# Probabilities of an attention made with the keys on the partitions, by a second product, in place of transposing them

### Which function is being tuned?

```python
def _attn_ref(q, k, v):                       # batch 4, heads 8, positions 576, width 64, all float32
    scores = scale * np.matmul(q, k.transpose(0, 1, 3, 2))
    mask = block_i >= block_j                 # blocks of 64 positions: causal by block
    scores = np.where(mask, scores, -1000000000.0)
    scores = scores - np.max(scores, axis=-1, keepdims=True)
    attn = np.exp(scores)
    attn = attn / (np.sum(attn, axis=-1, keepdims=True) + 1e-09)
    return np.matmul(attn, v)

x = attention(q, k, v)                        # as 2304 tokens x 512
h = max(x @ w1, x @ w2, x @ w3)               # 512 -> 768
y = h @ w_out                                 # 768 -> 512
h2 = y @ w_in; out = (h2 * cos(h2)) @ w_out2  # 512 -> 2048 -> 512
```

### What was edited?

The scores are made twice. A first product, of the high parts alone and with the queries on the partitions (tiles of 128 queries, moved by 64), serves only for the maxima. These are transposed, copied by ScalarE and put by DMA as a row into the tile `q_lm`. A second pair of products makes the scores with the keys on the partitions: (k low over k high) with (q high over q high), then (k high, with a row of ones and rows of the mask) with (q low, with the row of negated maxima and rows that mark the blocks). ScalarE takes exp twice, once into `pt_h` (float32r) and once in place in PSUM, and VectorE subtracts. The tile of v gets a column of ones between its high and low parts, so that the product with the values gives the sums as row 64; the product with the values is now three passes (high v and high p, low v and high p, high v and low p) of 65, 64 and 65 output rows in place of two of 128. The sums go by DMA to 64 partitions, their inverses through DRAM to all. The high parts of q and k are copied within SBUF by DMA. The walk is one period longer.

```diff
-ROWS = [P, P, P, P, S - 4 * P]
-KEYS = [P * (t + 1) for t in range(4)] + [S]
+PAD = P // 2
+TILE_Q = [P * t - PAD for t in range(S // P + 1)]
+NT = len(TILE_Q)
+SEEN = [P * t + PAD for t in range(NT)]
+KEYS = [P, P, P, P, S - 4 * P]
-SCORES = {"A": (0, 1), "C": (3,), "D": (2, 4)}
+SCORES = {"1": (1, 2), "0": (3, 0), "4": (4,)}
+PARTS = [(1, P, P), (1, CUT, S - CUT), (3, 3 * P, S - 3 * P), (0, 0, CUT), (0, CUT, S - CUT), (4, 4 * P, S - 4 * P),
+         (2, CUT, S - CUT)]
+STEPS = {True: {"1": (0, 2), "2": (2, 4), "3": (4, 6), "4": (6, 7)}, False: {"1": (1, 3), "3": (4, 6), "4": (6, 7)}}
+VALUES = {"A": (3, 0), "B": (4, 1, 6, 2, 5)}
-LAG = {"tA": 1, "tB0": 1, "tB1": 1, "tB2": 1, "vA": 1, "vB": 1, "inv": 1, "inv_out": 1, "inv_in": 1, "take": 1,
-       "norm": 2, "norm_low": 2, "split": -1, "load": -2, "load_v": -1}
-PE_PERIOD = ["sA", "tA", "sC", "tB0", "G2", "tB1", "sD", "tB2", "G1", "vA", "vB", "G3"]
-DVE_PERIOD = ["inv", "sA", "tA", "sC", "tB0", "norm", "G2", "tB1", "sD", "tB2", "split", "norm_low", "G1", "W1", "take", "W2", "G3"]
-ACT_PERIOD = ["tA", "eA", "tB0", "eC", "G2", "tB1", "norm", "split", "W2", "tB2", "eD", "W1", "G1", "take", "split_v", "G3"]
+LAG = {"x1": 1, "x2": 1, "x3": 1, "x4": 1, "vA": 2, "vB": 2, "take": 2, "sum": 2, "inv": 2, "inv_out": 2, "inv_in": 2,
+       "norm": 3, "norm_high": 3, "norm_low": 3, "split": -1, "load": -1, "load_v": -1}
+PE_PERIOD = ["vA", "vB", "s1", "s0", "x1", "x2", "G1", "s4", "x3", "G3", "x4", "m", "G2"]
+DVE_PERIOD = ["s1", "s0", "x1", "x2", "G1", "s4", "x3", "norm", "G3", "x4", "inv", "norm_low", "low", "G2", "W1", "W2"]
+ACT_PERIOD = ["W1", "take", "x1", "x2", "G1", "x3", "G3", "x4", "m", "norm_high", "split", "G2", "W2", "split_v"]
+SP_PERIOD = ["copy", "load", "sum", "load_v", "G1", "G3", "m", "inv_out", "inv_in", "G2", "W1"]
-G_SLOTS = [3, 2, 3, 2, 3, 2, 3, 2, 1] + [4, 3, 2, 3, 2, 3, 2, 2] + [6, 6, 5, 6, 5, 6, 5, 5] + [6, 6, 5, 6, 5, 6, 5, 4, 4]
+G_SLOTS = [2, 2, 2, 2, 2, 2, 2, 2, 2, 2, 2] + [3, 3, 3, 3, 2, 3, 3, 2] + [5, 6, 5, 6, 5, 6, 5, 6] + [5, 6, 5, 6, 5, 6, 5, 6]
-assert N_PERIODS == N_MAIN + 2
+assert N_PERIODS == N_MAIN + 3
...
             def scores(n, s):
...
-                for t in SCORES[s]:
-                    last = scores_of(t, q_s[:, n % 2, P * t:P * t + ROWS[t]], k_h[:, n % 2, :], k_l[:, n % 2, :])
+                for t in tiles(n, s):
+                    at = 0
+                    while at < SEEN[t]:
+                        n_c = min(SEEN[t] - at, BANK - (S_AT[t] + at) % BANK)
+                        last = mm(S_ps[:, S_AT[t] + at:S_AT[t] + at + n_c], q_hm[:, n % 2, P * t:P * (t + 1)],
+                                  k_hm[:, n % 3, at:at + n_c], start=True, stop=True)
+                        at += n_c
...
+            def maxima(n):
+                pe.wait_ge(maxed["4"], n + 1)
+                nc.tensor.transpose(S_ps[0:NT, M_AT:M_AT + P], neg_max[:, 0:NT], ident[:]).then_inc(m_turned, 1)
+
+            def turned_scores(n, s):
+                if s == "1":
+                    pe.wait_ge(qk_copied[n % 2], 48 * (n // 2 + 1))
+                    pe.wait_ge(q_low, n + 1)
+                    pe.wait_ge(k_low, n + 1)
+                    pe.wait_ge(m_loaded[n % 2], 16 * (n // 2 + 1))
...
-                for j, t in TURNS[s]:
-                    last = nc.tensor.transpose(T_ps[0:ROWS[j], at:at + ROWS[t]],
-                                               prob[0:ROWS[t], n % 2, P_AT[t] + P * j:P_AT[t] + P * j + ROWS[j]],
-                                               ident[0:ROWS[t], 0:ROWS[t]])
-                    at += ROWS[t]
+                for j, q0, m in runs:
+                    keys, o = slice(P * j, P * (j + 1)), T_ps[:, at:at + m]
+                    mm(o, k_lh[:, n % 3, keys], q_hh[:, n % 2, q0:q0 + m], start=True, stop=False)
+                    last = mm(o, k_hm[:, n % 3, keys], q_lm[:, n % 3, PAD + q0:PAD + q0 + m], start=False, stop=True)
+                    at += m
                 last.then_inc(turned[s], 1)
 
             def values(n, s):
...
-                for j, c0, q0, m in VALUES[s]:
-                    for pt in (pt_h, pt_l):
-                        last = mm(O_ps[:, O_AT + q0:O_AT + q0 + m],
-                                  v_s[0:ROWS[j], n % 2, j, :, :].rearrange("p a d -> p (a d)"), pt[0:ROWS[j], c0:c0 + m],
-                                  start=j == 0 and pt is pt_h, stop=j == VALUES[s][-1][0] and pt is pt_l)
+                for i in VALUES[s]:
...
+                    mm(O_ps[0:D + 1, o:o + m], v_t[0:r, 0:D + 1], high, start=first, stop=False)
+                    mm(O_ps[0:D, o:o + m], v_t[0:r, D + 1:], high, start=False, stop=False)
+                    last = mm(O_ps[0:D + 1, o:o + m], v_t[0:r, 0:D + 1], low, start=False, stop=end)
...
# VectorE, before the early phase
+            for tile in (q_lm, q_hm, k_hm):
+                last = V.memset(tile[D:P, :, :].bitcast(F32), 0.0)
+            V.memset(v_s[:, :, :, D:D + 1].bitcast(F32), 1.0)
+            V.memset(k_hm[0:D, :, S:].bitcast(F32), 0.0)
+            V.memset(k_lh[:, :, S:].bitcast(F32), 0.0)
+            V.memset(q_hm[0:D, :, 0:PAD].bitcast(F32), 0.0)
...
+            dve.wait_ge(ident_in_sem, 16)
...
# VectorE
-            def take(n):
-                dve.wait_ge(x_lower, n + 1)
...
+            def normalise(n):
+                half, q0, pair = D * (n % 2), first_query(n), n // 2
+                dve.wait_ge(inv_loaded[n % 2], 16 * (n // 2 + 1))
...
+                V.tensor_tensor(x_f[half:half + D, pair % 2, q0:], o_f[0:D, n % 2, q0:], inv_b[0:D, q0:],
+                                ALU.mult).then_inc(x_normed, 1)
...
# ScalarE
             def exps(n, s):
...
-                for t in SCORES[s]:
-                    last = A(prob[0:ROWS[t], n % 2, P_AT[t]:P_AT[t] + KEYS[t]], scores_at(t, KEYS[t]), ACT.Exp,
-                             bias=neg_max[0:ROWS[t], t:t + 1], accum_out=row_sum[0:ROWS[t], n % 2, t:t + 1])
+                bank, at = step_at(n, s)
+                A(pt_h[:, at], T_ps[:, bank], ACT.Exp)
+                A(T_ps[:, bank], T_ps[:, bank], ACT.Exp).then_inc(exped[s], 1)
```

More of the change, by code:

```diff
@@ L20 @@
 SCALE = D ** -0.5
+MARKS = S // 64 - 1
 MASKED = -float(2 ** 30)
 BANK = 512
-ROWS = [P, P, P, P, S - 4 * P]
-KEYS = [P * (t + 1) for t in range(4)] + [S]
-P_AT = [sum(KEYS[:t]) for t in range(NT)]
-P_COLS = sum(KEYS)
+PAD = P // 2
[3 more added lines that the diff above has]
+KEYS = [P, P, P, P, S - 4 * P]
 CUT = 2 * P
@@ L46, in wholes @@
     return max(0, n + 1 - H)
-SCORES = {"A": (0, 1), "C": (3,), "D": (2, 4)}
[L51 to L70, removed]
+SCORES = {"1": (1, 2), "0": (3, 0), "4": (4,)}
+S_AT = {1: BANK, 2: BANK + SEEN[1], 3: 0, 0: SEEN[3], 4: 0}
+M_AT = BANK + P
+PARTS = [(1, P, P), (1, CUT, S - CUT), (3, 3 * P, S - 3 * P), (0, 0, CUT), (0, CUT, S - CUT), (4, 4 * P, S - 4 * P),
+         (2, CUT, S - CUT)]
+PT_AT = [sum(p[2] for p in PARTS[:i]) for i in range(len(PARTS) + 1)]
+PT_COLS = PT_AT[-1]
+STEPS = {True: {"1": (0, 2), "2": (2, 4), "3": (4, 6), "4": (6, 7)}, False: {"1": (1, 3), "3": (4, 6), "4": (6, 7)}}
+T_BANK = {True: {"1": 0, "2": 1, "3": 0, "4": 1}, False: {"1": 1, "3": 0, "4": 1}}
+VALUES = {"A": (3, 0), "B": (4, 1, 6, 2, 5)}
+E_TILES = (0, 1)
+E_KEYS = [P, 2 * P]
+E_AT = [0, P]
+E_TURNS = [(0, 0), (0, 1), (1, 1)]
+E_COLS = 3 * P
+E_VALUES = [(0, 0, 0, CUT), (1, CUT, P, P)]
 O_AT = 256
@@ L191, in walk @@
             item = n - LAG.get(name, 0)
-            if 0 <= item < N_MAIN and (whole(item) or name not in ("sA", "eA", "tA", "vA")):
-                if name not in ("load", "load_v", "split") or item >= FIRST_ITEM[name]:
+            if 0 <= item < N_MAIN and (whole(item) or name not in ("x2", "vA")):
+                if item >= FIRST_ITEM.get(name, 0):
                     step(name, item)
-FIRST_ITEM = {"load": 2, "load_v": 1, "split": 1}
+FIRST_ITEM = {"load": 2, "load_v": 1, "split": 1, "low": 1, "copy": 1}
 def program(nc, qT, kT, v, w1, w2, w3, w_out, w_in, w_out2, ident_in, y_d, out):
@@ L257, in program @@
         ve_raw = sb("ve_raw", [P, H, 2, 2, D], at=ve_at)
[L259 to L265, removed]
+        prob = sb("prob", [P, 2, 2 * E_COLS])
+        assert place[0] <= att_at
+        q_hm = sb("q_hm", [P, 2, PAD + S], F32R, at=att_at)
+        k_hm = sb("k_hm", [P, 3, S + PAD], F32R)
+        q_hh = sb("q_hh", [P, 2, S], F32R)
+        q_at = place[0]
+        q_lm = sb("q_lm", [P, 3, PAD + S], F32R)
+        k_at = place[0]
+        k_lh = sb("k_lh", [P, 3, S + PAD], F32R)
+        after = place[0]
+        q_raw = sb("q_raw", [P, 3, PAD + S], at=q_at)
+        k_raw = sb("k_raw", [P, 3, S + PAD], at=k_at)
+        assert place[0] == after
+        v_s = sb("v_s", [P, 2, NT, 2 * D + 1], F32R)
+        v_raw = sb("v_raw", [P, 2, NT, D])
         pt_h = sb("pt_h", [P, PT_COLS], F32R)
         pt_l = sb("pt_l", [P, PT_COLS], F32R)
-        x_low_t = sb("x_low_t", [P, S])
-        x_low = x_low_t[0:D, :]
-        inv_t = x_low_t[D:D + NT, 0:2 * P].rearrange("p (a b) -> p a b", a=2)
```

(159 more changed lines are left out.)

204 lines of the change are left out of this document (91 added, 113 removed).

### Where does the old version spend its time?

How to read it: one execution, slowest core, us unless ns; L and a number is a source line. 1 busy time by engine, 2 the same in 40 slices (tenths; PEclk the granted TensorE clock), 3 DMA queues, 4 the chain that set the end, 5 groups by cost and what they waited for, 6 DMA issues and landing times.

```text
span 985.7 us, 16516 instructions
## 1 busy us (share of the span) xinstructions
PE 960.0 (97%) x5826; PEld 871.5 (88%) x5826; DVE 577.2 (59%) x1181; ACT 583.5 (59%) x1319; POOL 141.1 (14%) x137
## 2 busy tenths in 40 slices
PE   8999999999999999999999999999999999999998
PEld 7877788888999988989999999999999999999996
DVE  6788656764545544545410158857657567576564
ACT  4677757764555555555422258866656666566565
POOL 2133212321121212212124400000000000000000
PEclk6699999999999999999999999999999999999999
DMA  9332322332121212121050042010010010100000
GB/s 251 78 120 77 87 82 73 81 81 85 37 79 55 73 49 72 51 58 53 13 196 27 31 144 84 1 65 1 1 64 0 10 54 0 64 0 0 32 1 33
DMA packets 61361, 58.17 MB, mean 59 GB/s; under 512 B 26192, under 2 KB 45424, under 8 KB 61296
## 3 DMA queue, kind: packets, MB, share of 16 engines
q1 hardware_dynamic: 59040, 56.73, 19.7%
q10 hardware_dynamic: 2256, 0.59, 0.3%
HBM read 47.78 MB, written 9.52 MB: 58 GB/s over the span
## 4 chain that ended last, share of the span: by engine, by line
PE 84%; ACT 7%; DVE 5%; issue 3%; POOL 1%; POOLq 0%; ACTq 0%
PE M_ps L675 8%; PE M_ps L676 7%; PE M_ps L677 7%; PE T_ps L630 6%; PE O_ps L648 5%; PE S_ps L752 4%; PE S_ps L751 4%; PE S_ps L750 4%; PE S_ps L539 3%; PE O_ps L728 3%; PE O_ps L726 3%; PE O_ps L727 3%; PE M_ps L728 3%; PE M_ps L726 3%; PE M_ps L727 3%
## 5 line engine op out<-in xcount | busy, mean ns | idle before, releaser
L675 PE MATMUL M_ps<-x,w_h 128*128 128x288 f32 (+2 forms) x576 | 179.1, 311 | 6.2 <-DVE x L891 6.2
L676 PE MATMUL M_ps<-x,w_l 128*128 128x288 f32 (+2 forms) x576 | 171.6, 298 | 0.0
L677 PE MATMUL M_ps<-x,w_h 128*128 128x288 f32 (+2 forms) x576 | 171.6, 298 | 0.0
L675 PEld LDWEIGHTS M_ps<-x,w_h 128*128 128x128 f32 x576 | 110.0, 191 | 9.5 <-DVE x L891 6.9
L676 PEld LDWEIGHTS M_ps<-x,w_l 128*128 128x128 f32 x576 | 110.3, 191 | 0.0
L677 PEld LDWEIGHTS M_ps<-x,w_h 128*128 128x128 f32 x576 | 110.2, 191 | 0.0
L1220 ACT ACTIVATE away<-rest 128x384 f32<-128x384 f32 x96 | 50.6, 528 | 98.9 <-DVE rest L973 98.9
L865 DVE TENSOR_TENSOR pt_l<-T_ps,pt_h 128x384 fp32r<-128x384 f32 (+2 forms) x120 | 69.0, 575 | 62.4 <-ACT pt_h L1135 62.3
L1135 ACT ACTIVATE pt_h<-T_ps 128x384 fp32r<-128x384 f32 (+2 forms) x120 | 60.8, 506 | 53.3 <-PE T_ps L630 50.0
L1119 ACT ACTIVATE prob<-S_ps,neg_max 128x512 f32<-128x512 f32 (+4 forms) x144 | 83.0, 583 | 15.0 <-DVE neg_max L850 15.0
L850 DVE TENSOR_REDUCE neg_max<-S_ps 128x1 f32<-128x512 f32 (+4 forms) x144 | 74.8, 553 | 22.0 <-PE S_ps L543 16.9
(11 more groups left out here) (145 smaller groups left out, 2368.8 us busy)
## 6 DMA issues: line engine op xcount, KB each, us to landing
k_raw<-kT SPq DMA_DIRECT2D x64, 144.0 KB, 2.9
q_raw<-qT SPq DMA_DIRECT2D x48, 144.0 KB, 2.8
w_raw<-w SPq DMA_DIRECT2D x18, 256.0 KB, 5.7
y_raw<-y_d SPq DMA_DIRECT2D x6, 768.0 KB, 4.7
out<-o_out SPq DMA_DIRECT2D x18, 256.0 KB, 2.1
v_raw<-v SPq DMA_DIRECT2D x32, 128.0 KB, 2.8
win_raw<-w_in SPq DMA_DIRECT2D x16, 256.0 KB, 6.4
w_raw<-w_out SPq DMA_DIRECT2D x16, 256.0 KB, 5.7
```

The lines of the kernel that those rows point to most:

```text
L675: mm(o, w_h, x_h, start=k == 0, stop=False)
L676: mm(o, w_l, x_h, start=False, stop=False)
L677: last = mm(o, w_h, x_l, start=False, stop=k == KM - 1)
```

### How long did it take before?

| | before |
|---|---|
| median of 3 runs | 986.08 us (985.34 to 987.57) |
| the profiled execution: its own time / its span | 987.51 us / 985.7 us |
| TensorE matmuls busy | 960.0 us (97%), 5826 matmuls |
| VectorE / ScalarE busy | 577.2 us (59%) / 583.5 us (59%) |
| GpSimd busy | 141.1 us (14%) |
| granted clock, mean | 0.979 |

### Faster or slower?

New time over old: 0.960, so faster.

The changed kernel takes 947.07 us against 986.13 us, a ratio of 0.960 (95% interval 0.9581 to 0.9619): 39.1 us less, 18 us more than forecast, and below the forecast range.

A forecast was written before the change was run, and what follows sets the result against it. The prediction took TensorE to set the time through batches 2 and 3, with VectorE and ScalarE limiting the early gain. 18 us late plus 7 early minus 4 at the start gave 21 us less: 965 us, range 953 to 984.

The forecast's parts named there:

- The late 16 heads: Heads of batches 2 and 3, where TensorE sets the time: its saving was counted in full, 18 us.
- The term per head: TensorE's time for one whole head falls from about 6.3 to 5.2 us, 1.1 us less.
- The early half: Early stretch, 60 to 200 us: shorter periods meet VectorE and ScalarE, so 7 us of about 15 is credited.
- The start: VectorE clears some 5,100 columns more before the first low halves, adding 4 us.
- The slower way: Chain from maxima to subtraction outlasts periods with few groups, costing 2 us in 17 early periods: 1,006 us; slower 0.12.

### Why was the prediction wrong?

The change makes the kernel 39.1 us faster (986.13 to 947.07 us, ratio 0.960); the forecast was 21 us, 965 us with a range of 953 to 984. The direction and the mechanism, TensorE's time for one head, were right; the sum missed one term altogether and undersized another.

**Main cause.** TensorE needs less time for the attention. The product from which the maxima are taken is one pass of high parts, 1,600 columns, with the mask in extra rows of the same product, where the scores before had two passes of 1,856 columns and four mask products. Taken from the start of each product to the start of the next, a whole head's scores went from 2.2 to 0.85 us, 38.5 us over all heads. The scores with keys on rows in place of the transposes gave another 19.9 us (a whole head 2.4 to 1.8 us), and the third pass over the values took 20.7 us (2.0 to 2.5 us). The kernel before with only its scores cut to one pass, without mask, kept its transposes and took 963.75 us, 22.4 us less; of TensorE's time that this saved, the mask products are about a sixth (0.17 of 1.1 us in a whole head). So more than half of the measured gain comes without touching the transposes. What dropping them gave (19.9 us) the third pass over the values took back (20.7 us); leaving that pass out of the changed kernel made it about 18 us faster (928.42 us).

**The late 16 heads, forecast 18 us, measured 37.5 us.** This is the step that failed. Here count TensorE's time for these heads and the groups of batches 1 to 3.
- The term per head was undersized: 6.3 to 5.2 us was read from the timeline of one period, 6.62 to 5.15 us were measured as means, 1.47 us instead of 1.1 for each head, 23.5 us instead of 18. Nearly all of the gap is on the side of before. Its scores were scaled by columns from two of five tiles, 1,984 columns with their mask product in 1.04 us; the other three, again 1,984 columns, took 1.18 us (312.46 to 313.06 and 313.35 to 313.93 us in the same period). The transposes took 2.4 us and not 2.3, since they cost more than the four that were read: where blocks of 128 and of 64 partitions alternate the next product mostly starts 0.20 us later instead of 0.11. The side of after was right within 0.1 us.
- There was no term for the projection groups (the products of the first feed-forward layer). They had the same matmuls before and after, so they were taken as constant, but in batches 1 to 3 they took 245.8 us before and 231.8 us after, 14 us less. This is the larger of the two misses, and the stretch from which the late half was judged, 400 to 560 us, holds none of it at the boundaries. The kernel before stopped TensorE three times for the last head pair of a batch (1.8 to 2.4 us), and behind the last two its clock was 0.50 for 3.4 us, with starts 0.24 instead of 0.13 us apart. The changed kernel walks one period longer and has its groups placed so that the pair is ready. That this is the schedule and not the new scores was shown by moving two groups in the kernel before: no other edit, 977.37 us, 8.8 us less, the groups of batches 1 to 3 9.7 us less and the first heads 2.4 us more. The reverse edit in the changed kernel, two groups earlier, brought two stops back but no slow clock, and cost only 1 us in all (948.20 us). Of the 4 us that the moved groups leave, 1.7 us is one wait for the low half of h, which the kernel before has with its groups moved too and the changed kernel has not. The other 2 us stand at the first product of a group behind the attention's products, where the next often starts 0.21 to 0.24 us later instead of 0.13: 46 times in the kernel before with its groups moved, 28 times in the changed one. No run tried either of these.

**The two together.** One pass and moved groups in the kernel before gave 954.14 us, 33.1 us less, against 31.2 us as the sum of the two alone. They carry most of the 39.1 us. From there to the changed kernel it is 7.1 us: by TensorE's time 24.2 us less for the step that replaces the transposes, 6.4 us less for the scores (1,600 columns for 1,856), 3.7 us less in the groups, 19.4 us more for the values and 6.2 us for the later start, 8.7 us less in all by this count (8.5 us by the spans).

**The early half, forecast 7 us of 15, measured about 9 us.** That TensorE's savings are in part taken back there was right. The first 16 heads saved 14.3 us, but the groups of batch 0 took 5.4 us more. The waits of TensorE in the changed kernel are for maxima (3.4 and 2.3 us), for the split of q (3.0 us) and for the low halves of the probabilities (3.2 us). The clock was 0.50 until 51.9 us, and 0.51 again for 3.4 us at 69 and at 96 us, as the busy times of these three stretches of the changed kernel show (clock third from the end); before, it was full from 43.0 us on through this stretch. From the first score of head 0 on, that is 15.2 us at half clock up to 200 us, against 4.5 us before; by an estimate from this, up to 5 us of TensorE's work is lost in the early half.

```profile
43.50:51.90 8.40, 7.55 (x32) 6.93 (x33) 4.20 (x10) 4.62 (x11) 0.50 (x1) 0.50 0.06 13
68.90:72.30 3.40, 3.40 (x16) 3.32 (x17) 1.94 (x7) 3.35 (x9) 0.68 (x1) 0.51 0.02 3
96.30:99.70 3.40, 3.40 (x17) 3.23 (x16) 1.84 (x7) 2.07 (x5) 0.00 (x0) 0.51 0.36 90
```

Both experiments that cut only TensorE's work say the same: with the scores in one pass the late 16 heads kept 1.17 us each, the early ones 0.68 us each, and the groups lost 6.2 us; without the third pass the late ones kept 0.74 us each, the early ones 0.40. Which of the waits starts the chain was not tried.

**The start, forecast 4 us against, measured 5.0 us at the first score and 6.0 us in the whole kernel.** VectorE's clearing ahead of the first low half (three operations of 1.66, 1.12 and 1.66 us and small ones) delays the first product of the early phase from 6.48 to 11.42 us and the first score of head 0 by 5.0 us. With the clearing on GpSimd the changed kernel takes 941.10 us; its first score comes 5.0 us earlier.

**The slower way, 1,006 us at 0.12,** had the chain of maxima, transpose, DMA and exps cost 2 us in each early period, 34 us. The waits named above are 12 us in all, 9 us of them on steps of this chain (the maxima and the low halves of the probabilities), and from 240 to 420 us matmuls are busy for 180.00 of 180 us.

### What carries over to other kernels?

A product that serves only to find a maximum for the exp does not need the low parts where the exact scores are made elsewhere, and a mask can ride in its free rows instead of a product of its own: here that gave 38.5 us of TensorE's time, and dropping the transposes that gave the change its name 19.9 us. Work that a change does not touch still belongs in the sum when the change moves the schedule: look at every wait of the bottleneck engine over the whole span, not in one stretch, ask whether the new order keeps it, and count the slow clock behind it. And a saving of the bottleneck engine's time is worth its full size only in stretches where that engine was full; here 1.17 us per head late and 0.68 us early for the same edit.

### What did the runs show of the hardware that was not expected?

- A stop of TensorE costs more than its length, sometimes. Behind both stops of 2.4 us the granted clock was 0.50 for 3.4 us, about 1.6 us more lost; behind a stop of 2.2 us, in the changed kernel with two groups placed earlier, it stayed at 1.00, and starts were 0.14 us apart from the second product on. What decides between the two no run shows. The low level is 1.2 GHz, the full one 2.4 GHz; starts of products of 288 columns lay 0.24 and 0.133 us apart.
- Products of 320 columns started 0.14 to 0.15 us apart with 128 and with 64 or 65 weight columns alike, so the narrower output of the three passes saved nothing there (before, one product in each head started 0.20 us after the one ahead of it). The Trainium skill gives, in "TensorE: Matmul & The Clock Gate", section Back-to-back issue gap, N / 2.4 + 2.5 ns for an isolated product, an estimate of 136 ns here by that page; the trace has 146 ns in the mean for these float32r products, and the measurement decides.
- A change between weights of 128 rows and of 64 rows goes with a gap. In the late stretch of the kernel before, a transpose behind one of the same height mostly started 0.11 us later (0.16 us at most), behind one of the other height 0.20 us later (once in a head 0.26 us), in both directions, and the same holds in the values, as its timeline of TensorE shows:

```profile
310.13 0.25 PE L648 MATMUL O_ps<-pt_h,v_s 128*128 128x192 f32 x1
310.22 0.28 PE L648 MATMUL O_ps<-pt_l,v_s 128*128 128x192 f32 x1
310.42 0.29 PE L648 MATMUL O_ps<-pt_h,v_s 64*128 64x64 f32 x1
```

Starts are 0.09 us apart within the 128 rows and 0.20 us apart at the change to 64. A whole head before had seven such gaps in and behind its transposes; after, its scores are all of 128 rows. That the height is the cause, and what this alone is worth, was not tried.
